# Diagonal terms of a linear-attention kernel: from matmuls to products by token, with the first tile reordered

### Which function is being tuned?

```python
def _attn_ref(r, k, v, w, u):                 # B, H, S, D = 4, 8, 768, 48
    for t in range(S):
        cur = np.einsum('bhd,bhe->bhde', u[None] * kt, vt)
        y[:, :, t] = np.einsum('bhd,bhde->bhe', rt, state + cur)
        state = wt[:, :, :, None] * state + np.einsum('bhd,bhe->bhde', kt, vt)

def _moe_ref(x, w_in, w_out):                 # 3072 tokens, 384 -> 2048 -> 384
    h = x @ w_in
    g = h * np.cos(h)
    return g @ w_out
...
```

### Which lines change?

The diagonal is made from r and k laid out by token, which are now loaded too: GpSimd multiplies r by k and then by u, VectorE sums over d, and a predicated copy puts the twelve columns into `A`. The twelve matmuls per quad are gone, and with them a use of the `ab` banks; the flag matmul goes into the bank of the last products, and the verdict is read there. In the first tile VectorE runs the scans of both quads before the rest (the bounds now stand between the decays and the prefix), both blocks `A` are cleared first and the diagonal is put in after the triangles. r, k and v by token come after the channel loads, and y is moved out of two buffers, by DMAs issued before the loads of tile 1 and before the last stage of weights. `x_low(0)` now comes ahead of VectorE's first steps of tile 1. GpSimd and VectorE swap which of the first four weight parts they split.

```diff
-POOL_FIRST, POOL_PARTS = [2, 3], {2: [4], 5: [5]}
-DVE_FIRST, DVE_PARTS = [0, 1], {6: [6], 8: [7]}
+POOL_FIRST, POOL_PARTS = [0,1], {2: [4], 5: [5]}
+DVE_FIRST, DVE_PARTS = [2,3], {6: [6], 8: [7]}
...
-USES = ["kt0", "kt1", "a01h0", "a01h1", "flag", "a2h0", "a2h1", "yp0", "yp1"]
+USES = ["kt0", "kt1", "a01h0", "a01h1", "a2h0", "a2h1", "yp0", "yp1"]
...
 @block.sync
+            def load_products(T, q):
+
+                wait(sp, diag_done, T, QUADS, q - 1 if (T, q) == (1, 0) else q)
+                sp.dma_start(r_tok[:, :, :, :], rtok_d[T, q]).then_inc(rk_in, 16)
+                sp.dma_start(k_tok[:, :, :, :], ktok_d[T, q]).then_inc(rk_in, 16)
...
+            for q in range(QUADS):
+                load_first(q)
+            for q in range(QUADS):
+                load_first_tokens(q)
+            load_weights(0)
+            load_weights(1)
+            load_weights(2)
+            move_y(0, 0)
+            move_y(0, 1)
+            load_quad(1, 0)
+            load_products(1, 0)
+            load_tokens(1, 0)
+            load_quad(1, 1)
+            load_tokens(1, 1)
+            load_weights(3)
+            sp.dma_start(phi[:, :, :], phi_d.rearrange("(k p) n -> p k n", p=P)).then_inc(phi_in, 16)
+            for T in range(1, NT - 1):
                 for q in range(QUADS):
+                    load_products(T + q, 1 - q)
                     load_quad(T + 1, q)
                     move_y(T, q)
                     load_tokens(T + 1, q)
...
 @block.gpsimd
             def diagonal(T, q, step):
+                if step == 4:
+                    wait(pool, rk_in, T - 1, 32 * QUADS, 32 * (q + 1))
+                    wait(pool, diag_done, T, QUADS, q)
+                    wait(pool, ends_done, T, QUADS, q + 1)
+                    g.tensor_tensor(r_tok[:, :, :, :], r_tok[:, :, :, :], k_tok[:, :, :, :], ALU.mult).then_inc(rku, 1)
                 if step == 5:
-                    wait(pool, kr_in[q], T - 1, 32, 32)
-                    reading_product(T, q)
+                    reading_product(T, q, r_tok)
...
-                wait(pool, diag_made, T, QUADS, q)
-                g.tensor_tensor(rk[:, :], rT[q][:, :], kT[q][:, :], ALU.mult).then_inc(rk_done, 1)
+            def reading_product(T, q, r):
+
+                wait(pool, rku, T, QUADS, q + 1)
+                u_q = ub[:, 4 * q * D:4 * (q + 1) * D].rearrange("p (a n) -> p a n", a=1).broadcast_to([P, CH, 4 * D])
+                g.tensor_tensor(r[:, :, :, :].rearrange("p c h d -> p c (h d)"),
+                                r[:, :, :, :].rearrange("p c h d -> p c (h d)"), u_q, ALU.mult).then_inc(rku_done, 1)
...
             def first_tile():
+                g.memset(A1[:, :, :, :, :], 0.0).then_inc(blank, 1)
                 for q in range(QUADS):
                     pool.wait_ge(first_k_in[q], 16)
-                    pool.wait_ge(first_r_in[q], 16)
-                    reading_product(0, q)
                     wait_apart(pool, (suffix_done, 0, QUADS, q + 1))
                     g.tensor_tensor(FIRST_K_END[q][:, :], kT[q][:, :], zs[q][:, :], ALU.mult).then_inc(k_end_done, 1)
+                pool.wait_ge(ends_done, QUADS)
+                pool.wait_ge(u_in, 16)
+                for q in range(QUADS):
+                    pool.wait_ge(first_rk_in[q], 32)
+                    g.tensor_tensor(FIRST_RTOK[q][:, :, :, :], FIRST_RTOK[q][:, :, :, :], FIRST_KTOK[q][:, :, :, :], ALU.mult).then_inc(rku, 1)
+                    reading_product(0, q, FIRST_RTOK[q])
...
 @block.tensor
-                if step == 7:
-                    j = use_of(q, "flag")
-                    bank = take(T, j)
-                    wait(pe, flag_done, T, QUADS, q + 1)
-                    t.matmul(bank[0:1, 0:FLAGS], ones[:, 0:1], flags[q][:, :], start=True, stop=True, skip_group_check=True)
-                    diagonal(T, q, bank, DIAG_AT).then_inc(ab_full[bank_of(j)], 1)
-                    pe.sem_inc(diag_made, 1)
...
-            def diagonal(T, q, bank, at):
...
-                for c in range(CH):
-                    for pp in range(PAIRS):
-                        m = 2 * (c * PAIRS + pp)
-                        last = t.matmul(bank[:, at + m:at + m + 2], rk[:, pp * TT + c * P:pp * TT + (c + 1) * P], u_cols[:, q, pp, :],
-                                        start=True, stop=True, skip_group_check=True)
...
 @block.vector
+            def diagonal_sum(T, q, r):
+                wait(dve, rku_done, T, QUADS, q + 1)
+                v.tensor_reduce(diag[q][:, :, :, :].rearrange("p c a h -> p c (a h)"), r[:, :, :, :], X, ALU.add).then_inc(diag_done, 1)
+
+            def diagonal_blocks(T, q, blocks):
+                wait(dve, diag_done, T, QUADS, q + 1)
+                return v.copy_predicated(
+                    blocks[:, :, :, :, :].rearrange("p h c a n -> p h (c a) n"),
+                    ident[:, :].bitcast(I32).rearrange("p (a b n) -> p a b n", a=1, b=1).broadcast_to([P, 2, CHUNKS, P]),
+                    diag[q][:, :, :, :].rearrange("p c (a o) h -> p h (c a) o", o=1).broadcast_to([P, 2, CHUNKS, P]))
...
             def first_tile():
                 for q in range(QUADS):
                     decays(0, q)
+                    chained()
+                    bounds(q)
                     scale(0, q, FIRST_SEED[q])
                     prefix(0, q, FIRST_SEED[q])
                     reading(0, q)
-                    bounds(q)
                 for q in range(QUADS):
                     first_states(q)
                     first_triangle(q, (0, 1), FIRST_BANKS[q][2:4], A01_DONE[q]).then_inc(first_a_read[q], 1)
                     first_triangle(q, (2,), FIRST_BANKS[q][0:2], A2_DONE).then_inc(chain, nth(own))
+                    diagonal_sum(0, q, FIRST_RTOK[q])
+                    diagonal_blocks(0, q, FIRST_A[q]).then_inc(spread, 1)
                     first_settle(q)
...
             first_tile()
+            x_low(0, X_OUT_SLOT)
             for slot in range(FIRST_SLOT, 0):
                 for T, q, step in quads_at(0, slot):
                     attention(T, q, step)
-            x_low(0, X_OUT_SLOT)
```

More of the change, by code:

```diff
@@ L102 @@
 A01_DONE = [3, 4]
-DIAG_AT = 16
+FLAG_AT = 400
 def use_of(q, name):
@@ L213, in build @@
         A1 = sb("A1", [P, 2, CH, PAIRS, P], where=other)
+        r_tok1 = sb("r_tok1", [P, CH, 4, D], where=other)
+        k_tok1 = sb("k_tok1", [P, CH, 4, D], where=other)
+        yT1 = sb("yT1", [P, PAIRS, TT], where=other)
         other.close()
@@ L232, in build @@
         TAIL = NT * CH // 4 * P + 4 * DM + DK * E * 32 + (2 + CH) * NS + 3 * 8 + P + 4 * EF + 8 * E * SPE
-        u_cols = sb("u_cols", [P, QUADS, PAIRS, 2], where=body)
+        ub = sb("ub", [P, DM], where=body)
         mask = sb("mask", [P, P], where=body)
@@ L239, in build @@
         rT = [sb(f"rT{q}", [P, COLS], where=body) for q in range(QUADS)]
-        rk = sb("rk", [P, COLS], where=body)
+        r_tok = sb("r_tok", [P, CH, 4, D], where=body)
+        k_tok = sb("k_tok", [P, CH, 4, D], where=body)
         v_tok = [sb(f"v_tok{q}", [P, CH, 4, D], where=body) for q in range(QUADS)]
@@ L296, in build @@
         FIRST_K_END, FIRST_SEED = [k_end, k_end1], [seed, seed1]
+        FIRST_YT = [yT, yT1]
+        FIRST_RTOK, FIRST_KTOK = [r_tok, r_tok1], [k_tok, k_tok1]
         FIRST_K_TOK, FIRST_A = [k_end_tok, k_end_tok1], [A, A1]
@@ L311, in build @@
         u_in = sem("u_in")
-        u_clear = sem("u_clear")
+        blank = sem("blank")
         phi_in = sem("phi_in")
@@ L323, in build @@
         chain = sem("chain")
-        rk_done = sem("rk_done")
-        diag_made = sem("diag_made")
-        first_diag = sem("first_diag")
+        first_rk_in = [sem(f"first_rk_in{q}") for q in range(QUADS)]
+        rk_in = sem("rk_in")
+        rku = sem("rku")
+        rku_done = sem("rku_done")
+        diag_done = sem("diag_done")
         spread = sem("spread")
@@ L339, in build @@
         first_kt_read = [sem(f"first_kt_read{q}") for q in range(QUADS)]
-        first_blocks = [sem(f"first_blocks{q}") for q in range(QUADS)]
         first_a_read = [sem(f"first_a_read{q}") for q in range(QUADS)]
@@ L495, in load_first, with load_first_tokens, load_weights @@
                 sp.dma_start(rT[q][:, :], rt_d[0, q]).then_inc(first_r_in[q], 16)
+            def load_first_tokens(q):
+                sp.dma_start(v_tok[q][:, :, :, :], vtok_d[0, q]).then_inc(v_in[q], 16)
                 if q == 0:
[L497 to L505, removed]
-                n = NF // NSTAGE
[L507 to L516, removed]
+                    sp.dma_start(ub[:, :], u_d).then_inc(u_in, 16)
+                sp.dma_start(FIRST_RTOK[q][:, :, :, :], rtok_d[0, q]).then_inc(first_rk_in[q], 16)
+                sp.dma_start(FIRST_KTOK[q][:, :, :, :], ktok_d[0, q]).then_inc(first_rk_in[q], 16)
+            def load_weights(stage):
+                n = NF // NSTAGE
+                for f in range(stage * n, (stage + 1) * n):
+                    sp.dma_start(win_raw[:, f, LO, :, :],
```

(55 more changed lines are left out.)

### What does the profiler show before the change?

One profiled execution on the slowest core, in us unless ns is written; L12 is line 12 of the kernel. 1 busy time (PEld: TensorE's weight loads), 2 busy tenths in 40 slices (PEclk: granted clock), 3 DMA queues, 4 the chain that ended last, 5 costly groups with the idle time before them and its releaser, 6 DMA issues.

```text
span 671.1 us, 12604 instructions
## 1 busy us (share of the span) xinstructions
PE 612.7 (91%) x4799; PEld 553.9 (83%) x4799; DVE 413.2 (62%) x816; ACT 375.6 (56%) x830; POOL 210.6 (31%) x179
## 2 busy tenths in 40 slices
PE   2935997999999999999999999999999999987984
PEld 2725997999999998999999999998999999975263
DVE  8787775575767676766766676857675443343122
ACT  1645663566756575575657575747575757752021
POOL 5151652333333333243333333333333223331000
PEclk9977996999999999999999999999999999998798
DMA  9970030403030404040404040403000029975238
GB/s 299 334 226 4 7 125 1 131 23 109 9 122 2 131 1 130 1 130 1 130 2 131 1 130 1 130 1 116 15 15 5 11 81 400 398 257 190 93 114 267
DMA packets 43125, 71.75 MB, mean 107 GB/s; under 512 B 4144, under 2 KB 29744, under 8 KB 43056
## 3 DMA queue, kind: packets, MB, share of 16 engines
q1 hardware_dynamic: 43056, 70.84, 31.8%
HBM read 61.39 MB, written 4.72 MB: 99 GB/s over the span
## 4 chain that ended last, share of the span: by engine, by line
PE 81%; DVE 7%; ACT 4%; DMA 3%; issue 2%; POOL 1%; SPq 0%; DVEq 0%; POOLq 0%; ACTq 0%
PE hb L1077 29%; PE yb L1092 27%; PE ab L947 3%; PE ab L923 3%; PE ab L917 3%; PE ab L935 3%; DVE zs L1313 2%; DMA over_att<-w_dram 2%; PE ab L959 2%; PE yb L1211 1%; PE hb L1238 1%; PE pb L1102 1%; PE ab L887 1%; DMA rT<-r_by_channel_dram 1%; PE pb L1111 1%
## 5 line engine op out<-in xcount | busy, mean ns | idle before, releaser
L626 POOL TENSOR_TENSOR g_lo<-ang,g_hi 128x384 fp32r<-128x384 f32 x128 | 133.1, 1040 | 359.9 <-ACT g_hi L759 359.9
L1077 PE MATMUL hb<-x_hi,win 128*128 128x384 f32 x768 | 228.4, 351 | 16.1 <-DVE x_lo L1521 12.9
L1092 PE MATMUL yb<-wout,g_hi 128*128 128x384 f32 x768 | 197.8, 338 | 0.0
L1077 PEld LDWEIGHTS hb<-x_hi,win 128*128 128x128 f32 x768 | 143.0, 191 | 27.0 <-DVE x_lo L1521 13.3
L754 ACT ACTIVATE ang<-hb 128x384 int32<-128x384 f32 x128 | 62.7, 490 | 154.1 <-PE hb L1077 153.7
L1528 DVE SCALAR_TENSOR_TENSOR ang<-ang,hb 128x384 f32<-128x384 int32 x128 | 70.7, 553 | 121.8 <-ACT ang L754 121.7
L1092 PEld LDWEIGHTS yb<-wout,g_hi 128*128 128x128 f32 x768 | 139.3, 190 | 0.3
L1077 PE MATMUL hb<-x_lo,win 128*128 128x384 f32 x384 | 130.2, 339 | 0.0
L1092 PE MATMUL yb<-wout,g_lo 128*128 128x384 f32 x384 | 129.4, 337 | 0.0
L1536 DVE SCALAR_TENSOR_TENSOR ang<-ang,hb 128x384 f32<-128x384 f32 x128 | 70.1, 548 | 70.6 <-ACT ang L767 70.6
L765 ACT ACTIVATE ang<-ang 128x384 f32<-128x384 f32 x128 | 67.2, 525 | 29.6 <-DVE ang L1528 29.5
(11 more groups left out here) (242 smaller groups left out, 698.1 us busy)
## 6 DMA issues: line engine op xcount, KB each, us to landing
over_att<-w_dram SPq DMA_DIRECT2D x8, 1536.0 KB, 12.7
zs<-zs_dram SPq DMA_DIRECT2D x16, 384.0 KB, 3.2
zp<-zp_dram SPq DMA_DIRECT2D x16, 384.0 KB, 3.9
kT<-k_by_channel_dram SPq DMA_DIRECT2D x16, 384.0 KB, 5.0
rT<-r_by_channel_dram SPq DMA_DIRECT2D x16, 384.0 KB, 6.6
over_win<-w_dram SPq DMA_DIRECT2D x4, 1536.0 KB, 12.9
over_wout<-w_dram SPq DMA_DIRECT2D x4, 1536.0 KB, 8.0
v_tok<-v_by_token_dram SPq DMA_DIRECT2D x16, 288.0 KB, 3.1
```

The source lines that it names most:

```text
L626: g.tensor_tensor(g_lo[(T * NF + f) % RING][:, :], ang[f % 2][:, :], g_hi[(T * NF + f) % RING][:, :].bitcast(F32), ALU.subtract).then_inc( ...
L1077: last = t.matmul(hb[f % 2][:, 0:TT], win[:, f, w, k, :], x[:, k, :], start=(n == 0), stop=(n == 3 * DK - 1))
L1092: last = t.matmul(yb[c][:, 0:DM], gx[(T * NF + f) % RING][:, c * P:(c + 1) * P], wout[:, f, w, :], start=(f == 0 and n == 0), stop=(f == N ...
```

### What were the times without the change?

| | |
|---|---|
| time before, median of 3 (lowest, highest) | 672.28 us (672.05, 675.18) |
| profiled execution: own time, span | 672.84 us, 671.1 us |
| TensorE busy | 612.7 us (91%) |
| VectorE busy | 413.2 us (62%) |
| ScalarE busy | 375.6 us (56%) |
| GpSimd busy | 210.6 us (31%) |
| chain that ended last, by engine | PE 81%, DVE 7%, ACT 4%, DMA 3%, issue 2%, POOL 1% |
| mean granted clock of TensorE | 0.966 |

### What was expected?

TensorE was taken to set the time from about 60 us on. From 672.3 us, minus 19.0 for the matmuls, plus 1 for collisions, minus 3 at the start, gave 651.3: predicted 651 us, range 644 to 659.

### Did it help?

The kernel now needs 3.1% less time.

The changed kernel takes 652.15 us (median of 4, 651.6 to 652.54), the kernel before 673.17 us beside it. The ratio is 0.9688, with a 95% interval of 0.9662 to 0.9713: faster by 21 us.

A forecast was written before the change was run, and what follows sets the result against it.

The forecast's parts named there:

- The twelve matmul records a quad: TensorE, 14 quads of the seven later tiles: removing the twelve diagonal matmuls, 1.36 us a quad, takes off 19.0 us.
- The new work on GpSimd and VectorE costs 1 us: GpSimd's two products (about 2.9 us a quad) and VectorE's extra reduction (about 0.7 us) cost 1 us through local collisions.
- No wait stands around the matmuls: Steady part: no wait stands around the 1.36 us of diagonal matmuls on TensorE; VectorE keeps its 1.88 us predicated copy.
- The start gives 3 us: First tile: x comes earlier, but tile 1's scans now stand before the first angle; 3 us gained there.
- The forecast's way to the other side: Longer chain GpSimd, VectorE, settled block makes TensorE wait 1.6 us in all 14 quads: about 676 us; slower given 0.03.

### Why the prediction came out right, and which of its terms did not

The forecast was 651 us and the kernel takes 652.15. The direction and its reason, matmuls taken from the engine that bounds, were right; that the number fits so closely is luck. The new work cost far more than forecast, and what the change freed in tile 0's slots (the layer slots of the first tile) was not in the sum at all; the two nearly cancelled.

**The twelve matmul records a quad (six calls, each recorded twice) leave the engine that bounds, 14 x 1.36 = 19 us.** The term is right as TensorE's work, and the largest single cause of the gain, about half of it: with the same amount of idle matmuls put back into the changed kernel it took 662.82 us, so of the 21 us they are 10.7, of which 5.0 lie in tile 0's slots, where the clock fell with them. It was wrong to credit all of the 19. In the steady tiles (the mean of tiles 2 to 5) the new kernel gains 1.52 us a tile (69.49 to 67.97), not 2.72. With the new work on GpSimd and VectorE left out it gains 2.85, so the saving is all there and is partly given back. The other half of the 21 us is there with the matmuls put back: by the profiles 2.65 us of it in the start, 3.95 in tile 0, 0.7 in tiles 1 to 6 and 1.7 in the end of the kernel.

**The new work on GpSimd and VectorE costs 1 us.** This is the mis-sized term. Leaving it all out gave 641.58 us, so it costs 10.6 us. The prediction looked at the larger piece and at a mean: GpSimd's 2.9 us a quad cost nothing that can be measured (650.43 us without them), and VectorE's busy share of 62% said nothing about the slot in which the sum over d, 0.75 us, stands. There VectorE has four pieces of work in a row: the gate (the product of h and its cosine), the sum, the copy of 1.9 us and the next angle (the argument of the cosine), and ScalarE waits for that angle: in one such slot 0.32 us before, 1.83 after, 1.04 without the sum. TensorE then waits for ScalarE in pieces of about 0.3 us; over four steady tiles it is idle 3.6 us of 271.9, against 0.2 of 277.9 before and 0.7 of 266.6 without the new work. That shows about half of the 5.4 us that the sum costs there; the other half is not visible as idle time. The sum of 0.75 us in 14 quads is 10.5 us of work, and 8.9 us of it is in the time.

**No wait stands around the matmuls, and the copy of the diagonal goes on as before.** That held for the steady quads of the kernel before, but the forecast read only one of them, and a term was missing. The diagonal used to pass through a bank that the last products of the quad needed next, so TensorE waited for VectorE's copy out of it when the copy was late. In tile 0's slots, where VectorE also splits weights, that was 2.91 us, and the granted clock was 0.50 to 0.73 over the 12 us around it. That stretch gave 8.9 us where the forecast had 2.7. With the right amount of matmuls put back and without that wait, 5.0 of the 8.9 were lost again. Three runs bear on the bank:

- With only the matmuls taken out of the kernel before, and the bank's turn kept, it took 664.19 us, 8 us less and not 19, and the waits for that copy grew from 3.6 to 13.0 us.
- The changed kernel without matmuls and without the new work took 641.58 us. It is 22.6 us faster than the run above; 9.3 of them lie in tile 0 and 9.0 in tiles 1 to 6, where TensorE waited 6.8 us for the copy (between 197 and 480 us) in the one and never in the other. The two also differ in their start and their loads, so this bounds what the bank's turn costs and does not price it.
- With a wait for the copy put back into the changed kernel it took 680.92 us, waiting 26.5 us, and tile 0 was as slow as before the change. That wait is for a later copy than the old one, so its 28.8 us are not the price of the old wait.

So what the matmuls are worth hangs on the bank: taken out with its turn kept they give 8 us, in the changed kernel, with it gone and the sum beside them, 10.7.

As to the clock at that place, around 100 us: it fell in the runs that had the wait and no matmuls, and in the run that had the matmuls and a wait of only 1.1 us ahead of them. With both gone it stayed at 1.00 in three profiles (the changed kernel, without any new work, without GpSimd's products), but in a fourth, with two orders of the start put back, it was 0.55 for 3 us. What part of the 8.9 us is the clock was not measured apart from the waits.

**The start gives 3 us.** The first layer slot came 3.07 us earlier. The reasoning, that an earlier x is mostly eaten by the scans of tile 1 which now stand behind it, fits the rows: x was cast 5.5 us earlier and the first angle came 2.4 us earlier. With the moves and the split of x back at their old places the kernel took 652.79 us, so these two are worth about a microsecond at most. The 3 us come from the rest of the new start, where among other things those scans take 2.00 us and not 8.05 (GpSimd no longer splits weights beside them); which part gives them stays open.

The forecast's way to the other side, TensorE waiting 1.6 us in every quad for the finished block `A`, did not happen: in the layer slots TensorE waited for it once, 0.3 us. (Its 676 us leaves out the 1 us and the 3 us of the sum; with them it would be 673.7.) What holds the new schedule back is the angle and not the block.

In the sum: forecast 19 - 1 + 3 = 21 us. Measured 21 us, made of 3.1 in the start, 8.9 in tile 0, 7.6 in tiles 1 to 6 and 1.7 in the end of the kernel, of which the last isn't explained. The new work cost 9.6 us more than forecast. Against that stand 6.2 us more than forecast in tile 0, after about 1.5 us of new work in its two quads (2/14 of 10.6, an estimate), and the 1.7 us in the end; neither was in the forecast.

### What carries over to other kernels?

When an engine that bounds is relieved, size what takes over in the slot in which the new work stands, not by its busy share: list what the helper engine does there between two links of the loop, and count each added piece in full if another engine waits behind it. Work moved off a busy engine may also have passed through a shared buffer; removing the work alone can uncover the wait that goes with the buffer (8 us gained instead of 19 here), so look for that wait in every part of the kernel and not in one steady cut. Before work is put back to price it, compare its records in the trace with those it stands for.

### What did the runs show of the hardware?

In these runs strings of two-column matmuls brought TensorE's granted clock down although the profile counts the engine busy. Behind a string of 24 records of 128x128 weights and two columns (2.84 us) the clock was 0.50 (1.2 GHz) for the next layer matmuls, each 384-column record taking 0.53 us instead of 0.33. Put where the kernel before had its own, such strings did so in 8 of 14 quads; put behind eight products and 24 sums of 48 columns, in all 14. With twelve records (1.36 us) in the steady tiles, between layer matmuls, the clock stayed at 1.00, before the change and with the matmuls put back. In tile 0, with twelve records and a wait of 0.8 us (before) or 1.1 us (put back) ahead of them, it fell. The Trainium skill, TensorE: Matmul & The Clock Gate, section "What's actually happening", says that the gate follows how busy the engine has been recently; here the profile counts it busy for 3.00 of 3.00 us and the clock falls all the same, so the profile's busy time of TensorE is not enough to judge its clock by.

VectorE's scans of 128 columns took 0.39 to 0.43 us each with GpSimd idle, and 3.30 and 3.57 us while GpSimd split weights of 128x1536. The predicated copy of 128x1536 took 1.87 to 1.91 us in the steady quads, and 4.09 us beside such a split in the first tile after the change.
